# Value and y products as three float32r products, the convolution during the attention, and 150 identity turns in the gap

### What does this kernel compute?

```python
# attention within clusters
q_assign, k_assign = argmax(q_n @ c_n), argmax(k_n @ c_n)
scores = where(q_assign == k_assign, q @ k.T / 8, -1e9)
x = softmax(scores) @ v                       # put together to (2, 768, 512)
# gated values
gate = sigmoid(sum(conv_w[k] * xp[:, k:k + S, :] for k in range(5)))
y = (gate * (x @ w_val)) @ w_out
# experts: one of 8 for each token
logits = y @ w_gate
# where sigmoid(y @ w_local) >= 0.5 a token keeps the expert of the token before it
e = fresh argmax or the expert before
out = softmax(logits)[e] * (relu(y @ w1[e]) @ w2[e])
```

### What does the change do?

Both products with w_val and w_out become sums of three float32r products of high and low parts. The parts of x are made at the end of the attention, those of the weights on GpSimd, those of the gated values on three engines. The convolution of a head pair is done within the attention, its tap on ScalarE one step behind, its four steps on VectorE at units 8 and 10 and, a step later, 0 and 4. The logits of the gates are made by quarters between the value products. The loads of q and k use one buffer instead of two, and the first load of w1 waits for the value products. The identity is turned 150 times instead of 60.

```diff
+TAP_AT = 6
+X_HI_AT = {0: (0, 2), 2: (4, 6), 4: (1, 3, 5)}
+X_LO_AT = {2: (0, 2), 4: (4, 6)}
+CONV_AT = {8: (1,), 10: (2,), 0: (3,), 4: (4,)}
-IDLE_TURNS = 60
+IDLE_TURNS = 150
...
+            sp.wait_ge(val_ready, 4 * CT)
+            load_w1(0, 0)
...
+            split_weights(w_val_sb, w_val_hi, w_val_lo, w_val_in, w_val_split)
...
+                if n == STEPS:
+                    for m in X_HI_AT.get(i, ()):
+                        high_x(m)
+                if i == TAP_AT and n > 0:
+                    if n == STEPS:
+                        high_x(STEPS - 1)
+                    tap(n - 1)
...
                         for c in range(CT):
-                            mm = pe.matmul(banks[n % 4][:, 0:HALF], w_val_sb[:, c, m * P:(m + 1) * P],
-                                           xT[:, c, b, PAD + g * HALF:PAD + (g + 1) * HALF],
-                                           start=(c == 0), stop=(c == CT - 1))
+                            pe.matmul(into, w_val_hi[:, c, m * P:(m + 1) * P], x_hi[:, c, b, half(g)],
+                                      start=(c == 0), stop=False)
+                            pe.matmul(into, w_val_lo[:, c, m * P:(m + 1) * P], x_hi[:, c, b, half(g)],
+                                      start=False, stop=False)
...
+                        for c in range(CT):
+                            mm = pe.matmul(into, w_val_hi[:, c, m * P:(m + 1) * P], x_lo[:, c, b, half(g)],
+                                           start=False, stop=(c == CT - 1))
                         mm.then_inc(val_ready, 1)
-
+                        if m > 0 and b == 0 and g == 1:
+                            logits_of(m - 1)
+            logits_of(CT - 1)
...
                 for c in range(CT):
-                    mm = pe.matmul(banks[t % 4], gate[:, c, b, s:s + P], w_out_sb[:, c, :],
-                                   start=(c == 0), stop=(c == CT - 1))
+                    pe.matmul(banks[t % 4], gated_hi[:, c, b, s:s + P], w_out_hi[:, c, :], start=(c == 0), stop=False)
+                    pe.matmul(banks[t % 4], gated_hi[:, c, b, s:s + P], w_out_lo[:, c, :],
+                              start=False, stop=False)
...
+                for c in range(CT):
+                    mm = pe.matmul(banks[t % 4], gated_lo[:, c, b, s:s + P], w_out_hi[:, c, :],
+                                   start=False, stop=(c == CT - 1))
                 mm.then_inc(y_ready, 1)
...
@@ VectorE, in the loop over the units
                 if i == ODD_X_AT and n > 0:
                     take_x(2 * n - 1)
+                if n == STEPS:
+                    for m in X_LO_AT.get(i, ()):
+                        low_x(m)
+                for k in CONV_AT.get(i, ()):
+                    if 0 <= n - (1 if k < 3 else 2) < CT * B - 1:
+                        conv(n - (1 if k < 3 else 2), k)
```

More of the change, by code:

```diff
@@ L63 @@
 EVEN_SHARE_AT = 8
+TAP_AT = 6
+X_HI_ORDER = (0, 2, 4, 6, 1, 3, 5, 7)
+X_LO_POOL = (1, 3, 5)
+X_HI_AT = {0: (0, 2), 2: (4, 6), 4: (1, 3, 5)}
+X_LO_AT = {2: (0, 2), 4: (4, 6)}
+GATED_LO_POOL = (14, 15)
+GATED_LO_LAG = 6
+CONV_AT = {8: (1,), 10: (2,), 0: (3,), 4: (4,)}
 CHOICES_AT = {2: (0, 1, 2), 4: (3, 4)}
@@ L115, in build @@
         gate, gate_start = top("gate", [P, CT, B, S], xT_start)
+        w_outT_sb, start = top("w_outT_sb", [P, CT, DM], xT_start)
+        gate_w, start = top("gate_w", [P, CT, D], start)
+        centT, start = top("centT", [P, P], start)
+        cent_n, start = top("cent_n", [P, 2, D], start)
+        cent_sq, start = top("cent_sq", [P, D], start)
+        cent, start = top("cent", [P, D], start)
+        assert start >= gate_start + 4 * 2 * B * S
+        gated_lo = nc.alloc_sbuf_tensor_at("gated_lo", [P, CT, B, S], F32R, offset=gate_start)
+        gated_hi = nc.alloc_sbuf_tensor_at("gated_hi", [P, CT, B, S], F32R, offset=xT_start)
         w1_odd, start = top("w1_sb1", [P, CT, F], end)
@@ L126, in build @@
         ctx = ExitStack()
[L128 to L138, removed]
+        queries_start = nc.sbuf_base
+        qA = [[sb(f"qA{r}{a}", [P, S], F32R) for a in range(2)] for r in range(2)]
+        qB = [[sb(f"qB{r}{a}", [P, S], F32R) for a in range(2)] for r in range(2)]
+        kA = [[sb(f"kA{r}{a}", [P, S], F32R) for a in range(2)] for r in range(2)]
+        kB = [[sb(f"kB{r}{a}", [P, S], F32R) for a in range(2)] for r in range(2)]
+        qq = sb("qq", [P, 2, S])
+        kk = sb("kk", [P, 2, S])
         qk = [sb("qk0", [P, 2, S]), nc.alloc_sbuf_tensor_at("qk1", [P, 2, S], F32, offset=w2_in_start)]
@@ L144, in build @@
         k_take = sb("k_take", [P, 1])
-        qA = [[sb(f"qA{r}{a}", [P, S], F32R) for a in range(2)] for r in range(2)]
-        qB = [[sb(f"qB{r}{a}", [P, S], F32R) for a in range(2)] for r in range(2)]
-        kA = [[sb(f"kA{r}{a}", [P, S], F32R) for a in range(2)] for r in range(2)]
-        kB = [[sb(f"kB{r}{a}", [P, S], F32R) for a in range(2)] for r in range(2)]
+        cent_s = sb("cent_s", [P, 6])
+        cent_w = sb("cent_w", [P, H, BLK])
         lgT = sb("lgT", [P, HALF])
@@ L157, in build @@
         is_best = sb("is_best", [P, 4 * T, C])
-        pick = sb("pick", [P, 4 * T, C])
         first = sb("first", [P, 4 * T])
@@ L174, in build @@
         shares = [sb(f"shares{i}", [P, HALF]) for i in range(2)]
-        assert nc.sbuf_base <= xT_start
+        assert nc.sbuf_base <= gate_start, (nc.sbuf_base, gate_start)
         ctx.close()
         ctx = everything
+        w1_sb = [sb("w1_sb0", [P, CT, F]), w1_odd]
+        w2_hi = [sb("w2_hi0", [P, FT, DM], F32R), w2_hi_odd]
+        w2_lo = [sb("w2_lo0", [P, FT, DM], F32R), w2_lo_odd]
+        x_hi = nc.alloc_sbuf_tensor_at("x_hi", [P, CT, B, S], F32R, offset=queries_start)
+        x_lo = nc.alloc_sbuf_tensor_at("x_lo", [P, CT, B, S], F32R, offset=queries_start + 4 * CT * B * S)
+        assert 8 * CT * B * S <= nc.sbuf_base - queries_start
+        start = nc.sbuf_base
+        carry_line = sb("carry_line", [1, 2, N])
+        expert_line = sb("expert_line", [1, N])
+        w_val_hi = nc.alloc_sbuf_tensor_at("w_val_hi", [P, CT, DM], F32R, offset=start)
+        hidden_hi = nc.alloc_sbuf_tensor_at("hidden_hi", [P, FT, P], F32R, offset=start)
+        hidden_lo = nc.alloc_sbuf_tensor_at("hidden_lo", [P, FT, P], F32R, offset=start + 4 * FT * P)
+        rowsT = nc.alloc_sbuf_tensor_at("rowsT", [P, CT, P], F32, offset=start + 8 * FT * P)
+        rows_out = nc.alloc_sbuf_tensor_at("rows_out", [P, DM], F32, offset=start + 8 * FT * P + 4 * DM)
+        rows_in = nc.alloc_sbuf_tensor_at("rows_in", [P, ROW], F32, offset=start + 8 * FT * P + 8 * DM)
+        assert start + 8 * FT * P + 8 * DM + 4 * ROW <= nc.sbuf_base
+        w_out_hi = sb("w_out_hi", [P, CT, DM], F32R)
         y_row = sb("y_row", [P, TT, ROW])
@@ L233, in build @@
         cent_w_ready = sem("cent_w_ready")
-        qq_in = [sem(f"qq_in{r}") for r in range(2)]
-        kk_in = [sem(f"kk_in{r}") for r in range(2)]
+        qq_in = sem("qq_in")
+        kk_in = sem("kk_in")
+        conv_in = sem("conv_in")
         qk_in = [sem(f"qk_in{r}") for r in range(2)]
@@ L267, in build @@
         pool_own = sem("pool_own")
-        weights_in = sem("weights_in")
+        w_val_in = sem("w_val_in")
+        w_out_in = sem("w_out_in")
+        w_val_split = sem("w_val_split")
+        w_out_split = sem("w_out_split")
+        x_hi_ready = sem("x_hi_ready")
+        x_lo_ready = sem("x_lo_ready")
+        x_lo_pool = sem("x_lo_pool")
+        gated_hi_ready = sem("gated_hi_ready")
+        gated_lo_ready = sem("gated_lo_ready")
+        gated_lo_pool = sem("gated_lo_pool")
+        logits_part = sem("logits_part")
         w1_here = [[sem(f"w1_here{r}{i}") for i in range(2)] for r in range(2)]
@@ L521, in _, with split_weights @@
                 split(n)
+            def split_weights(whole, hi, lo, here, done):
+                pool.wait_ge(here, 16)
+                pool.tensor_scalar(hi[:, :, :], whole[:, :, :], 1.0, 1.0, ALU.mult, ALU.mult).then_inc(done, 1)
+                pool.wait_ge(done, 1)
+                pool.tensor_tensor(lo[:, :, :], whole[:, :, :], hi[:, :, :].bitcast(F32),
+                                   ALU.subtract).then_inc(done, 1)
+            pool.wait_ge(q_split, 2 * (STEPS - 1))
+            pool.wait_ge(k_split, 2 * (STEPS - 1))
+            split_weights(w_val_sb, w_val_hi, w_val_lo, w_val_in, w_val_split)
+            for j, n in enumerate(X_LO_POOL):
+                c, b = n // B, n % B
+                pool.wait_ge(x_hi_ready, X_HI_ORDER.index(n) + 1)
+                pool.tensor_tensor(x_lo[:, c, b, :], xT[:, c, b, PAD:], x_hi[:, c, b, :].bitcast(F32),
+                                   ALU.subtract).then_inc(x_lo_pool, 1)
             pool.wait_ge(x_ready, 2 * STEPS)
+            split_weights(w_out_sb, w_out_hi, w_out_lo, w_out_in, w_out_split)
             pool.memset(blank[:, 0:DM + 1], 0.0).then_inc(blank_ready, 1)
@@ L529, in _ @@
                       channel_multiplier=1).then_inc(blank_ready, 1)
```

(165 more changed lines are left out.)

82 lines of the change are left out of this document (33 added, 49 removed).

### Where does the old version spend its time?

How to read it: one execution, slowest core, us unless ns; L and a number is a source line. 1 busy time by engine, 2 the same in 40 slices (tenths; PEclk the granted TensorE clock), 3 DMA queues, 4 the chain that set the end, 5 groups by cost and what they waited for, 6 DMA issues and landing times.

```text
span 575.1 us, 10050 instructions
## 1 busy us (share of the span) xinstructions
PE 546.1 (95%) x3372; PEld 420.9 (73%) x3373; DVE 353.5 (61%) x649; ACT 273.5 (48%) x481; POOL 129.7 (23%) x133
## 2 busy tenths in 40 slices
PE   3789999999999999989999998999999999999994
PEld 1776767677777777745554447999999999999994
DVE  6486868686868687649982510555556547555551
ACT  3466767676767677644324110333334435333330
POOL 1727272727272720000000070010000000000100
PEclk9989999999999999999999998999999999999998
DMA  8905050505050105007930044616383274745641
GB/s 307 344 2 193 27 193 29 193 27 193 29 193 29 29 28 175 2 1 258 309 112 1 2 183 175 210 47 227 129 260 101 78 269 152 217 172 187 223 152 33
DMA packets 34427, 78.96 MB, mean 137 GB/s; under 512 B 4787, under 2 KB 6871, under 8 KB 34392
## 3 DMA queue, kind: packets, MB, share of 16 engines
q1 hardware_dynamic: 29464, 67.29, 35.1%
q0 software_dynamic: 2240, 6.31, 2.9%
q10 hardware_dynamic: 2688, 4.93, 2.7%
HBM read 63.52 MB, written 12.88 MB: 133 GB/s over the span
## 4 chain that ended last, share of the span: by engine, by line
PE 89%; DMA 4%; issue 2%; DVE 2%; ACT 2%; POOL 0%; SPq 0%; ACTq 0%; POOLq 0%; DVEq 0%
PE sq L953 20%; PE pv L814 12%; PE misc L796 11%; PE pv L965 5%; PE pv L966 5%; PE pv L970 5%; PE sq L885 4%; PE sq L872 4%; PE st L872 4%; PE st L885 3%; PE sq L785 3%; PE st L786 3%; PE st L785 3%; PE sq L786 3%; DMA qk<-in_qkT 2%
## 5 line engine op out<-in xcount | busy, mean ns | idle before, releaser
L953 PEld LDWEIGHTS sq<-rowsT,w_sb 128*128 128x128 f32 x1024 | 118.4, 194 | 2.8 <-DVE rowsT L1227 1.5
L953 PE MATMUL sq<-rowsT,w_sb 128*128 128x128 f32 x1024 | 118.6, 277 | 1.3 <-DVE rowsT L1227 1.3
L603 ACT ACTIVATE prob<-prob,row_min 128x768 f32<-128x768 f32 x96 | 89.3, 930 | 13.8 <-DVE prob L1064 13.5
L796 PEld LDWEIGHTS misc<-ident,prob 128*128 128x128 f32 x576 | 66.0, 142 | 29.4 <-ACT prob L603 15.5
L796 PE MATMUL misc<-ident,prob 128*128 128x128 f32 x576 | 81.9, 278 | 2.9 <-DVE probT L1071 1.8
L1071 DVE COPY probT<-misc 128x384 f32<-128x384 f32 x96 | 53.4, 557 | 45.9 <-PE misc L796 45.9
L1153 DVE TENSOR_TENSOR w_lo<-w_in,w_hi 128x1024 fp32r<-128x1024 f32 x64 | 74.4, 1221 | 4.2 <-ACT w_hi L682 3.7
L713 ACT ACTIVATE hidden_hi<-sq 128x512 fp32r<-128x512 f32 x32 | 19.1, 598 | 121.1 <-PE sq L953 121.1
L814 PE MATMUL pv<-probT,v_tok 128*64 128x384 f32 x384 | 72.3, 497 | 4.0 <-ACT lg_tok L582 2.3
L595 ACT ACTIVATE probT<-misc 128x384 f32<-128x384 f32 x96 | 47.0, 489 | 60.1 <-PE misc L796 60.1
L682 ACT ACTIVATE w_hi<-w_in 128x1024 fp32r<-128x1024 f32 x64 | 62.9, 1048 | 16.0 <-DMA w_in<-in_w 9.9
(11 more groups left out here) (176 smaller groups left out, 772.1 us busy)
## 6 DMA issues: line engine op xcount, KB each, us to landing
w_in<-in_w SPq DMA_DIRECT2D x32, 512.0 KB, 4.5
w_sb<-in_w SPq DMA_DIRECT2D x32, 512.0 KB, 3.4
qk<-in_qkT SPq DMA_DIRECT2D x8, 768.0 KB, 4.7
qq<-in_qqT SPq DMA_DIRECT2D x8, 768.0 KB, 6.1
kk<-in_kkT SPq DMA_DIRECT2D x8, 768.0 KB, 7.9
scattered<-blank SPq DMA_DIRECT2D x21, 257.0 KB, 6.9
rows_in<-scattered ACTq DMA_DIRECT2D x18, 257.0 KB, 3.9
v_tok<-in_v SPq DMA_DIRECT2D x16, 192.0 KB, 2.5
```

The source lines that it names most:

```text
L603: act.activation(p[:, :], p[:, :], ACT.Exp, scale=-1.0, bias=row_min[:, u % KEPT_MIN:u % KEPT_MIN + 1], accum_out=sums[k % 2][:, 2 * (j % ...
L796: mm = pe.transpose(misc[:, g, cols(j)], prob[u % KEPT][:, cols(3 * g + j)], ident[:, :])
L953: mm = pe.matmul(banks[f // 4][:, (f % 4) * P:(f % 4 + 1) * P], w1_sb[r][:, c, f * P:(f + 1) * P], rowsT[:, c, :], start=(c == 0), stop=(c ...
```

### How fast was the old version?

| what | value |
|---|---|
| median of 3 runs | 576.19 us |
| profiled execution: its own time, its span | 576.82 us, 575.1 us |
| busy over the span: TensorE, VectorE, ScalarE, GpSimd | 95%, 61%, 48%, 23% |
| 40 to 220 us (attention): TensorE, VectorE, ScalarE busy | 176.7, 134.1, 127.2 us of 180 us |
| turns of probabilities waiting for a copy by VectorE, by ScalarE, whole run | 1.8, 1.0 us |
| 265 to 295 us (values): TensorE, VectorE busy | 30.0, 29.4 us of 30 us |
| first product of the first expert block, 64 records | 9.04 us from 355.68 us |
| granted clock, 350 to 360 us | 0.83 |
| taps of the convolution on ScalarE | 8, 922 ns each |

### Did it help?

New time over old: 1.0286, so slower.

The changed kernel took 593.48 us (median of 4 runs, 589.15 to 594.32 us) beside 576.35 us for the kernel before (median of 4): a ratio of 1.0286, 95% interval 1.0234 to 1.0339. It is 17 us slower. The profiled execution took 593.62 us, its span is 591.9 us.

What follows compares the result with a forecast made beforehand. TensorE was taken to bound the kernel from 258.8 us to the end of y; before that, turns of probabilities wait for VectorE's and ScalarE's copies. Sum: 576.2 - 8.2 + 11 = 579 us, range 568 to 587 us.

Steps and rivals of the forecast that it cites:

- The convolution in the attention: In the attention, convolution steps on VectorE and taps on ScalarE add 1.6 us per head pair, seven times: 11 us.
- VectorE's slack between two units of work: In the attention, two convolution steps, 2.1 us, overrun VectorE's slack of about 1.4 us by 0.7 us.
- The step that failed: Work added to the attention: 28 convolution steps at 1.02 us on VectorE, seven taps at 0.92 us on ScalarE; 11 us.
- The value product: After the attention, 192 float32r matmuls at about 0.177 us take 34.0 us on TensorE instead of 41.3 us.
- the stage of y: After the value product, 144 float32r matmuls at about 0.233 us take 33.6 us on TensorE instead of 41.2 us.
- The 150 turns: Between y and experts, 16.7 us of turns; experts start only 5 us sooner, near 348.5 us; lower clock spared, 2 us.
- The other side that was named: In the attention, VectorE and ScalarE absorb the added work in idle time; kernel takes 568.5 us; faster given 0.35.

### Why was the prediction wrong?

The forecast was 579 us, 568 to 587 us, slower as the likeliest outcome; 593.48 us were measured, above the range. The kernel before took 576.35 us.

**The cause of the slowdown.** The attention lasts 20.5 us longer from its first to its last step (230.8 instead of 210.3 us), more than all that the cheaper products save. Half of it is none of the parts that the change is about. The room for the new tensors was found by loading q and k into one buffer instead of two; with two buffers put back alone the kernel took 584.99 us, 8.5 us less, and the attention 10.3 us less. With one buffer GpSimd's splits of q and k into high and low parts begin only when the loads land, and then run under VectorE's choice of a cluster for each token, once in each step. A product there that reads two SBUF tensors took 2.05 us instead of 0.56 us, and TensorE's turns of the probabilities wait for the copies that VectorE makes behind it, 8.3 us from 40 to 220 us. With two buffers that product took 0.56 us again and this wait was 2.6 us. The Trainium skill, "SBUF — State Buffer", sections "SBUF: two separate sides" and "Who interferes with whom", has a rule for this: a VectorE instruction with two SBUF inputs and a GpSimd instruction that reads SBUF exclude each other for a whole instruction. The trace agrees for the choice: 2.05 us under a GpSimd subtract, 0.56 us clear of it.

**The convolution in the attention, estimated at 11 us with the taps.** That it would lengthen the attention was right, the size was not: with the four convolution steps of each head pair taken out of the attention alone, it shrank by 7.0 us. The reason given, their length against VectorE's slack between two units of work, isn't borne out. In a run with the convolution steps in the attention replaced by operations nearly as long (944 ns) that read one SBUF tensor and never waited for GpSimd, most steps of the attention took 30.4 us (one, in which a comparison waited for GpSimd, 34.3 us); with nothing in their place they took 30.5 us in the mean. With two buffers, 0.87 of the 1.17 us that the convolution adds to a step of the attention are a wait of the choice of clusters: GpSimd's splits are held up by a convolution step and then end under a comparison, which takes 1.43 instead of 0.56 us. This was read from the traces; no run added length alone and left every collision as it was. The taps on ScalarE, which the estimate charged too, cost nothing that can be seen: with two buffers and no convolution steps inside, the steps took 28.85 us, 28.89 us before, with the taps in them.

**The step that failed: that the convolution steps on VectorE and the taps on ScalarE, 11 us, were all that was added to the attention.** The forecast took the durations of the rows as fixed, and put at nothing two smaller edits in the same diff: the single buffer, which costs 10 us, and the split of w_val on GpSimd. In the stretch of the latter 3.4 us are left when single buffer and convolution are both undone: an operation on six columns took 3.27 us there, TensorE stood 1.6 us, and its granted clock was 0.66 in the 5 us behind. That it is this split was read from the trace; no run took it away.

**The value product, forecast to shrink by 7 us.** From the first value product to the first product of y it took 45.3 us instead of 45.0 us. The pace of the float32r products was right (four in 0.69 to 0.71 us), but GpSimd's split of w_out stretched a step of the last convolution to 5.33 us, and TensorE stood 3.2 us for the gating and then ran for a while at 0.32 us a matmul instead of 0.18 us (granted clock 0.83 from 290 to 300 us). With that split held back alone the stage took 40.3 us; 1.2 us of the rest were a wait for a low part of x that GpSimd made. By the medians the kernel kept only about 2 us of it, which the scatter of the runs doesn't settle: the stage of y behind it took 3.0 us longer, with TensorE waiting 2.2 instead of 0.7 us for the tokens' experts between the tiles of y, and a granted clock of 0.83 from 330 to 340 us. In the changed kernel the stage of y shrank by 7.0 us, where 7.6 us had been forecast.

**The 150 turns, forecast to delay the experts by nearly 10 us and to save 2 us of lower clock.** Right. The gap grew by 9.2 us and the experts behind it took 3.5 us less. With 60 turns put back alone the kernel took 588.36 us, 5.1 us less: the experts started 8.0 us earlier, and 2.1 us went to a granted clock of 0.78 and 0.88 in the 10 us after the turns ended.

**The other side that was named**, that idle time absorbs the added work and the kernel takes 568.5 us (the forecast's own terms give 568.0 us), fell with the attention, which lasts 20.5 us longer although VectorE still had 23.8 us of idle time ahead of its copies from 40 to 220 us. This rival left out the collisions with GpSimd as well.

### What carries over to other kernels?

When a diff moves buffers to make room, ask what each moved load or split now waits for, and under which operations of other engines it will then lie; here the moved timing of GpSimd's splits cost 10 us, the 28 convolution steps added to VectorE 7 us. Look for such a collision in the mean duration of an operation whose shape didn't change, since hardly any idle time stands before it. A filling of a gap pays only up to the arrival of what ends the gap; here the turns beyond it cost 8.0 us and gave back 2.1 us of clock.

### What was not expected of the hardware?

A VectorE operation on 128x6 elements that reads one SBUF tensor, 0.16 us by itself, took 3.80 us while GpSimd subtracted 128x2048 elements. Operations that read PSUM, alone or with SBUF, kept their times: the cap of the scores 0.95 us, the gating 0.54 us. GpSimd pays too: its subtract of 128x768 elements took up to 2.57 us over a convolution step on VectorE, 1.84 us without. The runs with one buffer also scatter more than those with two: 589.15 to 594.32 us against 584.91 to 585.41 us. With one buffer DMA landings release the splits, with two TensorE's progress does; that this is the reason isn't shown.
